# A routed two-layer kernel: route marks taken ahead of the copies, a weight split in seven pieces, tables one tile sooner, and loads behind the first gather

## The chip, the cores and the metric

The kernel runs on one core of a Trainium2 chip. The metric is device time in microseconds (us) of one execution. One further execution is profiled, and all rows below come from it: TensorE is PE (its weight loads PEld), VectorE is DVE, ScalarE is ACT, GpSimd is POOL and SyncE is SP. SP here only issues DMAs. POOL issues DMAs too, above all the indirect ones that scatter rows.

## The reference

Three steps on 14336 tokens of 192 numbers (4 x 3584 tokens, float32):

1. A causal convolution: each of 8 heads (24 columns each) mixes a token with the six before it, with softmax weights of its own.
2. A first expert layer: a token whose skip score is positive goes to the one of 8 experts with the highest logit, and becomes `x + gate * relu(x @ w1[e]) @ w2[e]`, with the hidden size 1024. Other tokens pass unchanged.
3. A second expert layer over all tokens: the expert is that whose normalized embedding is nearest, and the result is `gate * relu(x @ w1[e]) @ w2[e]`.

```python
logits = xc @ w_gate
e_idx = np.argmax(logits, axis=1)
...
h = np.maximum(xc[mask] @ w1[e], 0.0)
y[mask] = gate_w[mask, None] * (h @ w2[e])
```

Products are made to near float32 exactness: each operand is a high part (rounded to fp32r) and a low part (the rest), and the products that matter are summed. Whoever reads `hi` and `lo` in names reads these parts.

## The kernel before, in words

**Stage one** walks over 8 groups of 14 blocks of 128 tokens. In step k (0 to 7) of group g, PE convolves head k of the group g+1, transposes two blocks of group g, and forms the router scores of two blocks of step k-2. ACT copies convolved rows out of PSUM (`evacuate`) and makes the high part of each transposed block (`copy` of ACT), DVE makes the low part (`copy` of DVE, two instructions, lines 1613 and 1615). PE may transpose step k only when DVE has copied step k-2.

When all scores of group g-1 are there, DVE finds each token's expert and place while group g runs: `mark_scores` (line 1627 on), `mark_codes` (1640 on), `mark_buckets` (1650 on), then PE counts places in `positions`, and `place` (1669 on) writes the row numbers. ACT's `exponentials` gives the gates. Only then may POOL scatter the group: 14 indirect DMAs (line 1495), which put each row into its expert's bucket in HBM. Each engine runs its instructions in the order in which they are written; a wait holds all that is behind it.

In group 6 (`WEIGHTS`), DVE and ACT also split the first expert's weights, 3 instructions each: ACT at step 2 (`split_high`, lines 428 and 432), DVE at step 5 (`split_low1`, `split_low2`, lines 443 and 449).

**The first layer** runs in tiles of 256 rows. Four tiles come ahead of the loop (two each of expert 0 and 1); their rows are read back by SP as soon as the first six groups are scattered (`load_ahead`, line 1398), so that they do not wait for the last two. In a tile, PE makes the first product (line 1118, four quarters q), transposes the next tile's rows (1099), then makes the second product (1129, 1134). ACT and DVE turn each quarter into `h_hi` and `h_lo` (631, 875), DVE adds up the result (`finished`), and marks and places the rows of the tile before for layer two (`mark_row`, `place_row`).

Which expert a tile of the loop has is known only from **tables** that DVE makes: `rows_dve` (where each tile's rows begin) and `infos_dve` (its expert). POOL's first gather of a loop tile (line 467) waits for `rows_dve`, for all 112 scatters of stage one, and for the buffer. Meanwhile SP reads the rows of the second layer's three early tiles (line 1424, into `work`) and then the third expert's weights (lines 408 to 411).

**The second layer** is a similar loop; the change does not touch it, apart from the time at which its early rows are read.

## Time and profile before

| | |
|---|---|
| three executions | 1155.73, 1174.14 and 2098.83 us, median 1174.14 |
| profiled execution | 1153.14 us, of which the span is 1151.6 |
| PE busy | 1095.3 us (95%) |
| DVE busy | 764.4 us (66%) |
| ACT busy | 559.4 us (49%) |
| POOL busy | 467.4 us (41%) |
| chain that ended last | PE 76%, DVE 12%, issue 6%, DMA 2%, POOL 1% |

A matmul's busy time is modelled, so 95% does not say that PE runs at its peak. The chain is followed back from the last instruction; it passes PE almost throughout, but in the first 220 us it also passes DVE, POOL and DMA, and that is where the change acts. Times in rows are counted from the start of the span. The granted clock in the windows is TensorE's, as a share of its full 2.4 GHz: 0.50 is its lower level, 1.2 GHz.

### The profile page before, as it was taken

Reading aid. Unit: us, or ns where it says so; the run is one execution under the profiler, and the core shown is the slowest. Engines: PE = TensorE matmul, PEld = TensorE weight load, DVE = VectorE, ACT = ScalarE, POOL = GpSimd, SP = SyncE. Lnnn points to the kernel's source line nnn. Section 1 sums busy time; section 2 is a strip of 40 time slices with the busy share of each in tenths; the row PEclk is TensorE's granted clock in tenths of the full one; section 3 lists DMA queues with packets and bytes.
Section 4 is the critical chain, followed back from the end, with each engine's and each line's share of the span. In section 5 each row is a group of like instructions: output and inputs, shape, how many; then the busy total and the mean of one; then the engine's idle time right before and its main releaser. Section 6 shows DMA issues by size and latency. Waiting matters only on the chain.

```text
span 1151.6 us, 28235 instructions
## 1 busy us (share of the span) xinstructions
PE 1095.3 (95%) x8172; PEld 1052.9 (91%) x8173; DVE 764.4 (66%) x2242; ACT 559.4 (49%) x1524; POOL 467.4 (41%) x592
## 2 busy tenths in 40 slices
PE   5999969899999999999889999999999999999996
PEld 3878759799999999998889999999999999999996
DVE  6566768777777777777575656656566565565553
ACT  2444524334352534343355656656565565565553
POOL 1077777212121212121234544445445454454443
PEclk9999959999999999999899999999999999999998
DMA  5455355413313223133033131314113113111111
GB/s 168 137 179 169 109 169 174 128 36 93 100 31 100 68 64 96 30 105 92 24 100 114 53 106 47 113 49 112 49 42 113 49 43 113 49 47 49 49 49 39
DMA packets 63797, 99.43 MB, mean 86 GB/s; under 512 B 10147, under 2 KB 49786, under 8 KB 63632
## 3 DMA queue, kind: packets, MB, share of 16 engines
q1 hardware_dynamic: 42000, 48.28, 15.0%
q0 software_dynamic: 21760, 50.69, 14.8%
q8 instruction: 20, 0.33, 0.1%
q14 instruction: 17, 0.14, 0.1%
HBM read 64.47 MB, written 34.97 MB: 86 GB/s over the span
## 4 chain that ended last, share of the span: by engine, by line
PE 76%; DVE 12%; issue 6%; DMA 2%; DVEq 1%; POOL 1%; ACT 1%; SPq 1%; POOLq 0%
PE ph L1118 32%; PE py L1129 21%; PE py L1134 10%; PE ph L1726 2%; PE ph L1727 2%; DVE h_lo L875 1%; DVE xrow L1589 1%; PE pt L1107 1%; DVE w1s L443 1%; DVE y_sum L935 1%; DMA xg<-bucket_rows 1%; POOL bucket_rows L1495 1%; PE py L1757 1%; PE py L1756 1%; PE pu L1147 1%
## 5 line engine op out<-in xcount | busy, mean ns | idle before, releaser
L1129 PE MATMUL py<-w2s,h_hi 128*128 128x384 f32 x1472 | 440.8, 363 | 0.5 <-DVE h_lo L875 0.5
L1118 PE MATMUL ph<-xa_hi,w1s 128*128 128x256 f32 x1472 | 388.5, 285 | 6.5 <-issue 4.4
L631 ACT ACTIVATE h_hi<-ph 128x512 fp32r<-128x512 f32 x368 | 218.2, 593 | 313.1 <-PE ph L1118 311.7
L1134 PE MATMUL py<-w2s,h_lo 128*128 128x192 f32 x1472 | 346.2, 256 | 1.9 <-DVE h_lo L875 1.7
L875 DVE SCALAR_TENSOR_TENSOR h_lo<-ph,h_hi 128x512 fp32r<-128x512 f32 x368 | 249.2, 689 | 124.5 <-ACT h_hi L631 111.4
L1118 PE MATMUL ph<-xb,w1s 128*128 128x256 f32 x1472 | 294.9, 281 | 0.0
L1118 PEld LDWEIGHTS ph<-xa_hi,w1s 128*128 128x128 f32 x1472 | 279.7, 190 | 7.8 <-issue 5.7
L1134 PEld LDWEIGHTS py<-w2s,h_lo 128*128 128x128 f32 x1472 | 278.7, 191 | 2.3 <-issue 2.3
L1129 PEld LDWEIGHTS py<-w2s,h_hi 128*128 128x128 f32 x1472 | 270.8, 189 | 1.9 <-issue 1.0
L1118 PEld LDWEIGHTS ph<-xb,w1s 128*128 128x128 f32 x1472 | 227.4, 190 | 0.0
L1118 PE MATMUL ph<-xa_lo,w1s 128*128 128x256 f32 x736 | 207.2, 281 | 0.0
L477 POOL DMA_INDIRECT bucket_rows<-yrow,idx_out x66 | 65.0, 985 | 282.7 <-DVE idx_out L922 272.3
L1495 POOL DMA_INDIRECT bucket_rows<-xrow,idx_row x112 | 112.8, 1007 | 83.2 <-DVE xrow L1678 50.0
L1118 PEld LDWEIGHTS ph<-xa_lo,w1s 128*128 128x128 f32 x736 | 140.0, 190 | 0.0
L552 POOL DMA_INDIRECT out_rows<-work,idx_tok x118 | 124.0, 1051 | 37.8 <-issue 34.3
L538 POOL TENSOR_TENSOR g_nrm<-g_sqr,half 128x2 f32<-128x2 f32 x56 | 40.5, 722 | 193.6 <-ACT work L689 193.6
L707 ACT ACTIVATE y_part<-py,g_gate 128x192 f32<-128x192 f32 x118 | 49.7, 422 | 141.1 <-PE py L1129 141.0
L1030 DVE SCALAR_TENSOR_TENSOR work<-py,g_gate,y_part 128x192 f32<-128x192 f32 x118 | 48.0, 417 | 92.3 <-ACT y_part L707 91.9
L467 POOL DMA_DIRECT2D xg<-bucket_rows x89 | 52.2, 587 | 57.1 <-issue 57.1
L697 ACT ACTIVATE g_exp<-xg,g_bia,g_scl 128x8 f32<-128x8 f32 x112 | 43.1, 385 | 13.2 <-DVE g_bia L1015 10.0
L471 POOL DMA_DIRECT2D xg_rest<-bucket_rows x58 | 44.0, 758 | 2.1 <-issue 0.4
L1511 ACT ACTIVATE xrow<-ph 128x672 f32<-128x672 f32 x32 | 23.5, 733 | 40.8 <-PE ph L1727 39.6
(264 smaller groups left out, 1539.0 us busy)
## 6 DMA issues: line engine op xcount, KB each, us to landing
xg<-bucket_rows POOLq DMA_DIRECT2D x89, 202.0 KB, 2.8
w2raw<-in_moe_w SPq DMA_DIRECT2D x16, 768.0 KB
w1raw<-in_moe_w SPq DMA_DIRECT2D x16, 512.0 KB
w1raw<-in_moe_w SPq DMA_DIRECT2D x32, 256.0 KB
work<-in_x SPq DMA_DIRECT2D x4, 1440.0 KB, 8.1
work<-in_x SPq DMA_DIRECT2D x4, 1344.0 KB, 8.1
bucket_rows<-fill SPq DMA_DIRECT2D x24, 202.0 KB, 3.4
xg_rest<-bucket_rows POOLq DMA_DIRECT2D x58, 64.0 KB, 2.7
```

The lines of the kernel that those rows point to most:

```text
L467: pool.dma_start(xg[:, u, :, :].rearrange("p s r -> p (s r)"), rows[bass.ds(at, TILE), :].rearrange("(p s) r -> p (s r)", s=SUB)) \
L471: pool.dma_start(xg_rest[:, u, :].rearrange("p (s c) -> p s c", s=SUB), rows[bass.ds(at, TILE), P:D].rearrange("(p s) c -> p s c", s=SUB)) \
L477: pool.indirect_dma_start(out=rows, out_offset=bass.IndirectOffsetOnAxis(ap=idx_out[:, par, s:s + 1], axis=0), in_=yrow[:, par, s, :], in_ ...
L552: pool.indirect_dma_start(out=out, out_offset=bass.IndirectOffsetOnAxis(ap=idx_tok[:, par, s:s + 1], axis=0), in_=y_out[par][:, s, :], in_ ...
L631: act.activation(h_hi[:, 2 * q:2 * q + 2, :], ph[q][:, :].rearrange("p (c t) -> p c t", c=2), ACT.Relu).then_inc(layers[l]["h_high"], 1)
L707: act.activation(y_part[:, s, :], py[s][:, D:2 * D], ACT.Copy, scale=g_gate[:, s:s + 1]).then_inc(L["y_scaled"], 1)
L875: dve.scalar_tensor_tensor(h_lo[:, 2 * q:2 * q + 2, :].rearrange("p c t -> p (c t)"), ph[q][:, :], 0.0, h_hi[:, 2 * q:2 * q + 2, :].rearra ...
L1030: ins = dve.scalar_tensor_tensor(y_out[T.par][:, s, :], py[s][:, 0:D], g_gate[:, s:s + 1], y_part[:, s, :], ALU.mult, ALU.add)
L1118: ins = pe.matmul(to, w, v[:, :], start=n == 0, stop=n == len(parts) - 1)
L1129: return pe.matmul(py[s][:, 0:2 * D], h_hi[:, f, t], w2s[:, slot, f, :, :].rearrange("p c d -> p (c d)"), start=f == 0, stop=f == FC - 1)
L1134: return pe.matmul(py[s][:, 0:D], h_lo[:, f, t], w2s[:, slot, f, 0, :], start=False, stop=False)
L1495: pool.indirect_dma_start(out=rows, out_offset=bass.IndirectOffsetOnAxis(ap=idx_row[:, r, t:t + 1], axis=0), in_=xrow[r][:, t, :], in_offs ...
```

## The change

Stage one: `mark_scores` and `mark_codes` of the group before now stand ahead of the copy of step 0, `mark_buckets` behind it, `positions` and `place` at step 2 instead of 4, `exponentials` at step 0 instead of 2. The first expert's weights are split in seven pieces, one to a step, on both engines. First layer: `rows_dve` moves from tile two (before its marks) to the end of tile one. SP waits for the loop's first gather before it reads the early rows and the third expert's weights.

```diff
@@ -321,6 +321,7 @@
         e_pad = sem("early_padding_stored")
         w_raw = sem("weights_loaded")
         w_hi = sem("weights_high")
+        w_first = sem("first_weights_high")
         w_one = sem("first_weights_split")
         w_ready = sem("weights_split")
         WP = 3
@@ -448,6 +449,36 @@
             dve.wait_ge(w_hi, expert * WP + WP)
             dve.tensor_tensor(t2[:, :, 1, :], w2raw[:, :, :], t2[:, :, 0, :].bitcast(fp32),
                               ALU.subtract).then_inc(w_ready, 1)
+
+        PIECES = ((0, 0), (0, 1), (1, 0), (1, 1), (0, 3), (3, 6), (6, FC))
+        assert len(PIECES) == STEPS
+
+        def piece_of_weights(k):
+            a, b = PIECES[k]
+            if k < 4:
+                f = slice(b * (F // 2), (b + 1) * (F // 2))
+                return w1raw[:, a, f], w1s[:, 0, 0, a, f], w1s[:, 0, 1, a, f]
+            return w2raw[:, a:b, :], w2s[:, 0, a:b, 0, :], w2s[:, 0, a:b, 1, :]
+
+        def piece_high(act, k):
+            raw, high, _ = piece_of_weights(k)
+            ins = act.activation(high, raw, ACT.Copy)
+            if k < STEPS - 1:
+                ins.then_inc(w_first, 1)
+            else:
+                ins.then_inc(w_hi, WP)
+
+        def piece_low(dve, k):
+            raw, high, low = piece_of_weights(k)
+            if k < STEPS - 1:
+                dve.wait_ge(w_first, k + 1)
+            else:
+                dve.wait_ge(w_hi, WP)
+            ins = dve.tensor_tensor(low, raw, high.bitcast(fp32), ALU.subtract)
+            if k == 3:
+                ins.then_inc(w_one, 1)
+            if k == STEPS - 1:
+                ins.then_inc(w_ready, 1)
 
         def next_due(engine, l, k):
             return engine.value_load(tile_info[l][0:1, 1, bass.ds(k, 1)], min_val=0, max_val=E + SECOND * E)
@@ -963,8 +994,6 @@
                 par = j % 2
                 chain = Chain(dve, L["chain"], (j - 1) * LINKS[0])
                 low_parts(j)
-                if j == 2:
-                    rows_dve(dve, 0, step)
                 mark_row(dve, j, par, chain)
                 if j == 1:
                     split_low2(dve, 1, 1)
@@ -972,6 +1001,8 @@
                     dve.wait_ge(L[f"scattered{par}"], j // 2 * (16 * SUB))
                 finished(j, par, chain)
                 place_row(dve, j, par, chain)
+                if j == 1:
+                    rows_dve(dve, 0, step)
                 if j == 2:
                     infos_dve(dve, 0, step)
 
@@ -1419,6 +1450,7 @@
             for k in range(XR):
                 sp.wait_ge(a_sc[k], SCAT * len(range(k, NG, XR)))
             sp.wait_ge(e_pad, 16 * EARLY)
+            sp.wait_ge(layers[0]["loaded0"], 16)
             for t in range(EARLY):
                 at = E * CAP + t * TILE
                 sp.dma_start(x_early[t].rearrange("p s r -> p (s r)"),
@@ -1538,11 +1570,12 @@
                     if g + 1 < NG and k % 2 == 1:
                         evacuate(g + 1, k // 2)
                     copy(g, k)
-                    if k == 2 and g > 0:
+                    if k == 0 and g > 0:
                         exponentials(g - 1)
-                    if g == WEIGHTS and k == 2:
-                        act.wait_ge(w_raw, 16 * NW)
-                        split_high(act, 0)
+                    if g == WEIGHTS:
+                        if k == 0:
+                            act.wait_ge(w_raw, 16 * NW)
+                        piece_high(act, k)
                 if g + 1 < NG:
                     evacuate(g + 1, STEPS // 2)
 
@@ -1680,23 +1713,21 @@
 
             for g in range(NG):
                 for k in range(STEPS + 1):
+                    if k == 0 and g > 0:
+                        route = Chain(dve, a_rt, (g - 1) * ROUTE)
+                        mark_scores(g - 1, route)
+                        mark_codes(g - 1, route)
                     if k < STEPS:
                         copy(g, k)
                     if k == 0 and g > 0:
-                        route = Chain(dve, a_rt, (g - 1) * ROUTE)
-                        mark_scores(g - 1, route)
-                    if k == 1 and g > 0:
-                        mark_codes(g - 1, route)
+                        mark_buckets(g - 1, route)
                     if k == 2 and g > 0:
-                        mark_buckets(g - 1, route)
-                    if k == 4 and g > 0:
                         if g - 1 == NG - 1 - TAIL:
                             dve.wait_ge(a_pos, g)
                             ahead_dve(dve)
                         place(g - 1)
-                    if g == WEIGHTS and k == 5:
-                        split_low1(dve, 0, 0)
-                        split_low2(dve, 0, 0)
+                    if g == WEIGHTS and k >= 1:
+                        piece_low(dve, k - 1)
             route = Chain(dve, a_rt, (NG - 1) * ROUTE)
             mark_scores(NG - 1, route)
             x_low(dve, 0, 1)
@@ -1785,7 +1816,7 @@
                         convolve(g + 1, k)
                     if k < STEPS:
                         transposes(g, k)
-                    if k == 4 and g > 0:
+                    if k == 2 and g > 0:
                         positions(g - 1)
                     if g == 0 and k == 2:
                         pe.wait_ge(c_rw, 7)
```

**DVE, group 1 of stage one, steps 0 to 2** (`tail`, `rt_dif`: scores of group 0; `xT_lo`, `xT_b`: a copy; `hot`, `run`: buckets; `rt_take`: start of `place`). Before:

```order
L1615 TENSOR_TENSOR xT_b<-pt,xT_b 64x256
L1627 TENSOR_REDUCE tail<-py 128x238
L1632 TENSOR_SCALAR rt_do<-tail 128x14
L1633 TENSOR_REDUCE rt_max<-tail 128x28
L1634 TENSOR_TENSOR rt_dif<-tail,rt_max 128x224
L1613 TENSOR_TENSOR xT_lo<-pu,xT_hi 128x256
L1615 TENSOR_TENSOR xT_b<-pu,xT_b 64x256
L1640 SCALAR_TENSOR_TENSOR rt_hot<-rt_dif,rank 128x224
```

Now:

```order
L1660 TENSOR_REDUCE tail<-py 128x238
L1665 TENSOR_SCALAR rt_do<-tail 128x14
L1666 TENSOR_REDUCE rt_max<-tail 128x28
L1667 TENSOR_TENSOR rt_dif<-tail,rt_max 128x224
L1673 SCALAR_TENSOR_TENSOR rt_hot<-rt_dif,rank 128x224
L1677 TENSOR_REDUCE rt_rank<-rt_hot 128x28
L1678 SCALAR_TENSOR_TENSOR rt_mix<-rt_rank 128x14
L1680 TENSOR_TENSOR rt_mix<-rt_mix,rt_do 128x14
L1646 TENSOR_TENSOR xT_lo<-pt,xT_hi 128x256
```

The marks no longer stand behind the first copy, and only three copies (steps 0, 1, 2) are left between the scores and the end of `place`, where there were five, the first of them ahead of the marks.

**DVE, between tile one's places and tile two's low parts** (`idx_out`: end of `place_row`; `h_lo`: low parts of tile two; `s_cnti` to `tile_at`: `rows_dve`). Before, the low parts come first:

```order
L922 TENSOR_SCALAR idx_out<-y_at 128x2
L875 SCALAR_TENSOR_TENSOR h_lo<-ph,h_hi 128x512 x3
L882 TENSOR_TENSOR yT_lo<-pu,yT_hi 128x256
L883 TENSOR_TENSOR yT_b<-pu,yT_b 64x256
L875 SCALAR_TENSOR_TENSOR h_lo<-ph,h_hi 128x512
L864 TENSOR_TENSOR xa_lo<-pt,xa_hi 128x256
L870 TENSOR_TENSOR xb<-pt,xb 64x256
L774 TENSOR_SCALAR s_cnti<-s_cnt 128x8
```

Now the 15 table instructions stand ahead of them (the last three shown):

```order
L829 TENSOR_REDUCE tile_row<-jumps 128x71
L830 SCALAR_TENSOR_TENSOR tile_row<-iota_row,tile_row 128x71
L833 TENSOR_SCALAR tile_at<-tile_row 128x71
L906 SCALAR_TENSOR_TENSOR h_lo<-ph,h_hi 128x512 x3
L913 TENSOR_TENSOR yT_lo<-pu,yT_hi 128x256
L914 TENSOR_TENSOR yT_b<-pu,yT_b 64x256
```

So PE's second product of tile two, which reads `h_lo`, now stands behind the tables, and its count of tile two's marks no longer does by itself.

## Rows read from the trace of the kernel before

**Rows 1.** windows: length; PE, PEld, DVE, ACT, POOL busy; granted clock, DMA share, GB/s

```profile
76.00:93.00 17.00, 16.61 (x105) 13.45 (x104) 11.70 (x33) 7.59 (x21) 12.95 (x14) 1.00 0.53 165
...
147.00:158.00 11.00, 8.58 (x38) 7.39 (x38) 7.33 (x21) 3.07 (x11) 8.56 (x9) 0.50 0.80 238
...
172.00:178.00 6.00, 5.72 (x29) 5.72 (x30) 4.17 (x12) 1.62 (x3) 4.62 (x5) 0.55 0.36 88
...
207.00:219.00 12.00, 7.72 (x65) 7.52 (x66) 10.57 (x39) 4.00 (x9) 3.15 (x4) 1.00 0.88 222
```

**Rows 2.** timeline of POOL: start, length, engine, line, operation, idle before

```profile
55.17 1.15 POOL L1495 DMA_INDIRECT bucket_rows<-xrow,idx_row  x1 [49.40 <-DVE xrow L1678]
...
164.06 0.97 POOL L1495 DMA_INDIRECT bucket_rows<-xrow,idx_row  x1 [0.30 <-issue]
...
202.11 0.97 POOL L477 DMA_INDIRECT bucket_rows<-yrow,idx_out  x1 [0.30 <-issue]
...
209.06 0.59 POOL L467 DMA_DIRECT2D xg<-bucket_rows  x1 [4.69 <-issue]
```

**Rows 3.** the chain that ended last, in order of time: start, length, what

```profile
166.80 2.70 DMA xg<-bucket_rows
...
209.06 7.54 DMA xg<-bucket_rows
```

**Rows 4.** timeline of PE, the last scores of group 0

```profile
40.88 0.26 PE L1757 MATMUL py<-rs_b,xT_b 128*128 128x36 f32 x1
```

**Rows 5.** timeline of DVE, group 1: first copy, first mark, end of place

```profile
43.48 0.42 DVE L1613 TENSOR_TENSOR xT_lo<-pt,xT_hi 128x256 fp32r<-128x256 f32 x1 [3.81 <-ACT xT_b L1517]
...
44.37 0.65 DVE L1627 TENSOR_REDUCE tail<-py 128x238 f32<-128x476 f32 x1
...
53.99 0.24 DVE L1678 RECIPROCAL xrow<-rt_den 128x14 f32<-128x14 f32 x1
```

**Rows 6.** timeline of POOL while DVE splits weights

```profile
143.99 1.51 POOL L1495 DMA_INDIRECT bucket_rows<-xrow,idx_row  x1 [0.30 <-issue]
145.80 2.50 POOL L1495 DMA_INDIRECT bucket_rows<-xrow,idx_row  x1 [0.30 <-issue]
```

**Rows 7.** timeline of DVE, split of the first weights

```profile
143.43 2.36 DVE L443 TENSOR_TENSOR w1s<-w1raw,w1s 128x1024 fp32r<-128x1024 f32 x2
145.71 1.75 DVE L449 TENSOR_TENSOR w2s<-w2raw,w2s 128x1536 fp32r<-128x1536 f32 x1
```

**Rows 8.** tile w1raw, the split by DVE: ns min/median/max, first, last start

```profile
L443 DVE TENSOR_TENSOR w1s<-w1raw,w1s x32: 1216/1222/1227, 143.4 to 1015.1; 128x1024 f32 x26, 128x1024 fp32r<-128x1024 f32 x6
```

**Rows 9.** timeline of PE, groups 6 and 7 and tile zero

```profile
148.37 0.37 PE L1755 MATMUL py<-rs_a,xT_hi 128*128 128x36 f32 x1 [4.01 <-DVE xT_b L1615]
...
166.56 0.38 PE L1757 MATMUL py<-rs_b,xT_b 128*128 128x36 f32 x1
169.54 0.48 PE L1099 MATMUL pt<-ident,xg 128*128 128x128 f32 x1 [2.60 <-DMA xg<-bucket_rows]
```

**Rows 10.** timeline of DVE, tiles one and two

```profile
197.99 0.17 DVE L922 TENSOR_SCALAR idx_out<-y_at 128x2 int32<-128x2 f32 x1
...
203.32 0.17 DVE L774 TENSOR_SCALAR s_cnti<-s_cnt 128x8 int32<-128x8 f32 x1
...
207.28 0.20 DVE L802 TENSOR_SCALAR tile_at<-tile_row 128x71 int32<-128x71 f32 x1
```

**Rows 11.** timeline of PE, tiles two and three

```profile
201.48 0.42 PE L1129 MATMUL py<-w2s,h_hi 128*128 128x384 f32 x1
...
209.23 0.18 PE L1166 MATMUL pu<-hot,not_before_b 128*128 128x16 bf16 x1 [2.26 <-DVE run L907]
...
216.64 0.33 PE L1099 MATMUL pt<-ident,xg 128*128 128x128 f32 x1 [2.04 <-DMA xg<-bucket_rows]
```

**Rows 12.** timeline of SP's queue

```profile
206.12 0.35 SPq L408 DMA_DIRECT2D w1raw<-in_moe_w  x1
```

**Rows 13.** timeline of ACT, split of the third weights

```profile
241.43 2.00 ACT L428 ACTIVATE w1s<-w1raw 128x1024 f32 x2
```

## The prediction

> **What bounds the kernel now.** I read the windows first. In stage one PE is busy 16.61 of 17 us at full clock, and POOL issues 14 scatters in the same 17 us [rows 1]: two engines at their limit side by side. In POOL's timeline the reader is to see one long queue: the first scatter starts at 55.17, after 49.40 us of idle time that ended with DVE's `place` of group 0, and from there to the first scatter of layer one at 202.11 there is only the 0.30 us of issue between two scatters [rows 2]. A scatter costs 1.28 us of POOL (0.97 and 0.30), a group of 14 costs 17.9 us, a little more than PE needs for a group. So POOL never waits again, and whatever it ends, it ends at a time fixed by its start. The 84th scatter, the last of the first six groups, starts at 164.06 [rows 2]; SP's read of tile zero's rows follows at 166.80 and takes 2.70 [rows 3]; PE had its last scores at 166.56 and waited 2.60 us for that read [rows 9]. **POOL's queue sets the start of layer one, and its start sets the queue.**
>
> The next place is tile three. PE waited 2.26 us for tile two's marks, held up by the tables on DVE, and 2.04 us for the loop's first gather [rows 11]. That gather was issued at 209.06 [rows 2], 1.6 us after the tables' end at 207.48 [rows 10], and took 7.54 us [rows 3], because the DMA engines were 88% busy in that window [rows 1] with the weight loads that SP issued from 206.12 on [rows 12] and the early rows before them. The first read, in a quieter stretch, took 2.70 for the same 202 KB.
>
> **The change part by part.**
>
> *Marks ahead of copies.* PE's last scores of group 0 end at 40.88 + 0.26 = 41.14 [rows 4]. DVE then sat until the first copy of group 1 at 43.48, and began the marks at 44.37 behind it; `place` ended at 53.99 + 0.24 = 54.23 [rows 5]. Those 9.86 us hold the marks, the places and four copies of 0.89 us each (43.48 to 44.37). Now marks start at about 41.2, and three copies stand between: 9.86 - 0.89 = 8.97, end at 50.2. POOL starts **4.0 us** sooner, at about 51.2. PE's `positions` at step 2 must not hold it: buckets end at about 46.5, PE is through the transposes of step 2 at about 46.2, a stall of some 0.3 us in a group, which I let PE carry since POOL's 17.9 is longer than PE's 17.0. `exponentials` moves with it and is done long before `place` reads it. Later groups keep their margin: each `place` moves by the same 4 us as POOL.
>
> *Weights in pieces.* In group 6 PE stood 4.01 us behind DVE's split [rows 9] and its clock fell to half afterwards (0.50 in 147 to 158 [rows 1]). The work itself is 2.36 + 1.75 us on DVE [rows 7]; in pieces of 512 to 576 columns I estimate 0.69 us each, from 1.22 us for 1024 and 1.75 for 1536, 4.7 us in all. Spread over steps of 2.2 us in which DVE's copy needs 0.89, most of it is hidden; group 6 takes PE about 18.8 us instead of 22.4. This is worth nothing by itself: PE then only waits longer for tile zero's rows. What it can give is on POOL. Two scatters, started inside DVE's split, took 1.51 and 2.50 us instead of 0.97, 2.07 too much [rows 6], and each ended shortly after a DVE instruction did [rows 7]. So a scatter that starts during a split instruction is held until its end. With pieces of 0.69 and a scatter each 1.28 us the mean hold per piece is 0.69² / (2 x 1.28) = 0.19 us, 1.3 for seven. Gain **0.8 us**; bounds: 2.1 if no scatter starts in a piece, minus 2.7 if each piece holds one for its whole length (4.8 - 2.07). I take the mean because the two rhythms (2.2 and 1.28 us) are not tied.
>
> The Trainium skill (SBUF — State Buffer, Who interferes with whom) says that of VectorE's instruction with two SBUF inputs and GpSimd's, the first to start keeps the shared port and the other blocks fully. By that the pieces could be held in turn by scatters of 0.97 us; the row speaks against it here: all 32 splits took 1216 to 1227 ns [rows 8]. The same section says that tensor_tensor takes only the port's read side while descriptors are written, which would make the stretch no fault of the split; the sum would then lose these 0.8 us or gain 2.1, and the trace, with its ends matching, leans to the lock.
>
> So tile zero's rows are there 4.8 us sooner, at about 164.7 instead of 169.5.
>
> *Tables in tile one.* `rows_dve` takes 207.48 - 203.32 = 4.16 us [rows 10] and stood between tile two's low parts and its marks. Now it follows `idx_out` at 198.16 [rows 10] (times of before, all shifted alike), and ends at 202.3. Queued behind it on DVE are tile two's `h_lo`, `yT`, `xb` parts and marks; who waits is PE. Its second product of tile two started at 201.48 [rows 11] and can now start at about 203.0; its scores wait for the `yT` parts until 205.0; together a stall of about 2.3 us. The marks are ready at 208.3, while PE reaches them at 209.1. So the stall of 2.26 [rows 11] goes, and one of equal size comes: **0**, with bounds of -1 and +1 us.
>
> *Loads behind the gather.* The gather now waits for POOL's own queue: the two scatters of layer one from 202.11 on [rows 2] end at 204.4, and the last stage-one scatters have landed by then. It is issued at about 205.8, takes 2.7 to 3.5, and lands at 209. If loads were not the cause and it still took 7.54, it would land at 213.3. PE asks for it at 214.6 (216.64 - 2.04) [rows 11]; either way the 2.04 us are gone. Next late is DVE: `infos_dve` still stands ahead of tile three's low parts, and PE's scores there wait about 0.8 us for `yT`. Gain **1.2 us**. The third weights are issued some 5 us later than 206.12 [rows 12], read by ACT at 241.43 [rows 13]: covered by 30 us; without that cover each us late would be one on PE. The second gather runs beside those loads, and has 11 us until tile five asks for it.
>
> **The sum.** 4.0 + 0.8 + 0 + 1.2 = 6.0 us. From tile four on the same order runs on the same engines, so all of it should arrive at the end. The profiled execution took 1153.14: 1147.1. It lies 2.6 us under the lowest of the three timed runs (1155.73, which gives 1149.7) and 21 under their median of 1174.14, which is a run of scatter rather than of this sum. I state 1148.4.
>
> **Rivals.**
>
> *PE's side of stage one becomes the bound.* PE is nearly full [rows 1] and now waits for the buckets at step 2. With pitches of 17.5 us and the last group at half clock, as it ran before (148 to 166.9), its last scores end at 165 to 166 and not 161. Then PE comes after the rows. Gain 3.5 to 4.5 in all: 1149.2 (1148.6 to 1149.6). For it: long gaps in group 7, whose marks now precede all copies. Against: POOL's slower pitch gives PE 0.5 us more room in each group.
>
> *Pieces hold scatters.* If nearly each piece holds one, POOL loses 2.7 and the sum is 4.0 - 2.7 + 1.2 = 2.5: 1150.6. Decides if more than five of seven are hit.
>
> *Slower: the clock falls in tile two.* The granted clock fell to 0.50 across PE's wait of 4.01 us and stayed at 1.00 across waits of 2.26 and 2.04 [rows 1, 9, 11]. Now two stalls (1.5 and 0.9 us) lie within 4 us, inside a product. If the clock falls there and is down until tile three's first product ends, the remaining 4.3 us of tile two's second product and 5.3 us of the first product after it double: +9.6 - 6.0 = 3.6 slower, 1156.7. It decides from a joint stall near 4 us, that is if the tables take 1.6 us longer than they did. Against: PE works between the two.
>
> *More than forecast.* If the clock is up when tile zero starts (before: 0.55 in 172 to 178 [rows 1]), its first product saves another 2.5 us, and if no piece holds a scatter 1.3 more: 1143.3. Against: PE idles about 3 us ahead of it.
>
> *It does not do what it says.* Should POOL's start move but `place` of a later group come late, POOL would show waits on DVE again and the 4.0 us melt to 1 or 2; this is priced with the pieces.
>
> **How the numbers follow.** Forecast 0.60, PE's side 0.15, pieces or a late place 0.08, slower 0.07, more 0.10. No case lies 2% (23 us) off, which is about what a measurement of this kernel can tell from no change; only the scatter of runs, with 1174.14 as the median before, leaves 0.08 for faster and 0.03 for slower, 0.89 within. The range: 1142 takes in the best case, and 1168 (1174.14 - 6.0) the case that the middle run is again one like the middle one before, which lay 1.6% up; this reaches over the slower rival too.
>
> **What would show it.** POOL's first scatter at 51 to 52, no later waits on DVE, its 84th at 159 to 160; PE's first transpose of tile zero at 164 to 165.5 after a wait of 2 us or more; seven DVE splits near 0.69 us; in group 6 no PE wait over 1 us; tile two's second product behind `h_lo` by 1 to 2 us; no wait of PE for the loop's first gather, which lands in about 3 us; ACT's third split without a wait. The prediction is wrong if POOL starts sooner but tile zero does not, or if the 6 us are gone again before tile six.

## The result, and the profile after

The changed kernel takes **1147.99 us** (median of 4 runs, 1146.46 to 1150.63) against 1165.51 for the kernel before (1155.73, 1156.88, 1174.14 and one outlier of 2098.83). The ratio, without the disturbed runs, is **0.9934, interval 0.9909 to 0.9958**: faster by 0.66%, clearly apart from no change, and under the 2% from which a kernel counts as faster here. The profiled execution took 1146.46 with a span of 1144.9, where that of before had 1153.14 and 1151.6: 6.7 us less in both. The ratio above rests on two runs of the kernel before. Two later comparisons of the same two kernels, against 27 and 21 runs of it, gave 0.9965 (0.9942 to 0.9987) and 0.9947 (0.992 to 0.9974), medians 5.9 and 6.9 us apart.

The forecast was 1148.4 in a range of 1142 to 1168, with 0.89 on "within 2%" and 0.08 on "faster by over 2%". Time and range held. The step that failed is that of the resolution: the forecast took 2% (23 us) for about what a measurement can tell from no change, and so put a gain of 6 us under no change, where the comparison tells 0.25% to either side. Three of the steps under the sum failed as well, in what they named as the cause: that the pieces pay on POOL, that tile zero waits for its rows, and that everything after stage one shifts alike.

**Where the 6.7 us are.** I compare the start of each tile's first product on PE in the two traces:

| start of | before | after | gain so far | its source |
|---|---|---|---|---|
| tile zero | 172.28 | 168.16 | 4.12 | stage one |
| tile one | 184.78 | 179.67 | 5.11 | clock in tile zero |
| tile three | 209.34 | 204.10 | 5.24 | the tables, moved |
| tile four | 222.46 | 216.17 | 6.29 | no wait for the first gather |
| tile five | 234.97 | 228.29 | 6.68 | tile four |
| layer change | 549.03 | 542.48 | 6.55 | |
| end | | | 6.7 | |

**POOL.** Timeline of POOL after the change; columns are start, length, engine, line, operation, idle before it. The first row answers to the first of [rows 2], the last to its second:

```profile
51.24 1.15 POOL L1527 DMA_INDIRECT bucket_rows<-xrow,idx_row  x1 [45.47 <-DVE xrow L1711]
...
145.28 1.00 POOL L1527 DMA_INDIRECT bucket_rows<-xrow,idx_row  x1 [0.31 <-issue]
146.59 1.30 POOL L1527 DMA_INDIRECT bucket_rows<-xrow,idx_row  x1 [0.30 <-issue]
...
149.48 1.14 POOL L1527 DMA_INDIRECT bucket_rows<-xrow,idx_row  x1 [0.30 <-issue]
...
158.62 0.97 POOL L1527 DMA_INDIRECT bucket_rows<-xrow,idx_row  x1 [0.30 <-issue]
```

The queue starts 3.93 us sooner, and its 84th scatter 5.44 us sooner: in between, the two held scatters of [rows 6] (2.07 us too long together) have become two of 1.30 and 1.14 (0.50 too long). On DVE the pieces lie like this:

```profile
143.19 0.69 DVE L477 TENSOR_TENSOR w1s<-w1raw,w1s 128x512 fp32r<-128x512 f32 x1
...
144.68 0.76 DVE L477 TENSOR_TENSOR w2s<-w2raw,w2s 128x576 fp32r<-128x576 f32 x1
...
146.28 1.23 DVE L477 TENSOR_TENSOR w2s<-w2raw,w2s 128x576 fp32r<-128x576 f32 x2
```

The scatter of 1.30 is the one that started inside a piece with another right behind it; the one at 145.28 started in the last 0.16 us of a piece and lost 0.03.

**PE.** The same rows as [rows 9], after the change:

```profile
151.65 0.45 PE L1772 MATMUL pt<-ident,xrow 128*128 128x128 f32 x1 [2.98 <-DVE xT_b L1648]
...
165.21 0.38 PE L1788 MATMUL py<-rs_b,xT_b 128*128 128x36 f32 x1
165.43 0.47 PE L1130 MATMUL pt<-ident,xg 128*128 128x128 f32 x1
...
168.16 0.58 PE L1149 MATMUL ph<-xa_hi,w1s 128*128 128x256 f32 x1 [1.62 <-DVE xb L901]
```

The transposes of tile zero carry no wait. SP's read of its rows was issued at 161.15 (before at 166.80) and had landed by then; PE's own last scores end at 165.59 and set the time. (The read took 3.0 us, so it landed at about 164.2.) The 2.60 us of waiting of [rows 9] are gone, and with them the bound by POOL. In group 6 PE's longest wait is 0.64 us instead of 4.01; the wait of 2.98 is one of group 7, where DVE now does the marks ahead of the first copy.

The windows of the granted clock (columns: start and end, length; PE, PEld, DVE, ACT, POOL busy; granted clock, DMA share, GB/s):

```profile
140.00:150.00 10.00, 8.34 (x55) 6.59 (x54) 9.39 (x22) 5.95 (x17) 7.69 (x8) 1.00 0.53 160
150.00:155.00 5.00, 2.92 (x14) 2.38 (x15) 4.54 (x14) 1.15 (x4) 3.78 (x5) 0.57 1.05 315
155.00:160.00 5.00, 5.00 (x27) 4.82 (x25) 3.37 (x11) 1.37 (x5) 3.78 (x5) 0.50 0.56 185
...
165.00:170.00 5.00, 3.38 (x15) 2.88 (x16) 4.04 (x13) 1.24 (x5) 3.89 (x4) 0.50 0.25 86
170.00:178.00 8.00, 8.00 (x62) 7.95 (x61) 6.66 (x20) 5.38 (x10) 6.05 (x7) 0.93 0.35 103
...
200.00:212.00 12.00, 11.56 (x93) 11.23 (x93) 10.57 (x38) 3.88 (x9) 3.16 (x4) 1.00 0.71 195
```

Group 6 now runs at the full 2.4 GHz, group 7 at 1.2 GHz as before; the clock came back while tile zero's first product ran (0.93 in 170 to 178, where [rows 1] have 0.55 in 172 to 178). The first 30 of that product's 40 matmuls took 5.13 us instead of 6.11: the 1.0 us between the first two rows of the table.

**Tiles two and three.** PE's waits there, all of them over 0.3 us, where [rows 11] have 2.26 and 2.04:

```profile
197.89 0.41 PE L1160 MATMUL py<-w2s,h_hi 128*128 128x384 f32 x1 [1.46 <-DVE h_lo L906]
...
199.85 0.25 PE L1190 MATMUL pu<-rs_a,yT_hi 128*128 128x16 f32 x1 [0.58 <-DVE yT_b L914]
...
211.53 0.25 PE L1190 MATMUL pu<-rs_a,yT_hi 128*128 128x16 f32 x1 [0.44 <-DVE yT_b L914]
```

and POOL's and SP's side:

```profile
200.46 0.59 POOL L498 DMA_DIRECT2D xg<-bucket_rows  x1 [0.86 <-issue]
```

```profile
203.27 2.14 SPq L1456 DMA_DIRECT2D work<-bucket_rows  x3
205.73 0.35 SPq L409 DMA_DIRECT2D w1raw<-in_moe_w  x1
```

The gather went out at 200.46 and landed in 2.7 us, SP's early rows followed it at 203.27 and the third weights at 205.73. PE does not wait for the gather at all.

### The profile page after: what moved, and what is told of

Its sections match the earlier page's. It is cut to its first block, busy times and chain, and to the rows that moved or that the text cites. A ratio compares the mean times of both kernels' runs of the same rounds, so it can differ in the third digit from the quotient of the medians.

```text
span 1144.9 us, 28244 instructions
## 1 busy us (share of the span) xinstructions
PE 1093.2 (95%) x8172; PEld 1051.0 (92%) x8173; DVE 765.1 (67%) x2246; ACT 558.9 (49%) x1528; POOL 466.6 (41%) x592
## 4 chain that ended last, share of the span: by engine, by line
PE 79%; DVE 13%; issue 4%; DVEq 2%; POOL 0%; DMA 0%; ACT 0%; POOLq 0%
PE ph L1149 33%; PE py L1160 22%; PE py L1165 10%; PE ph L1757 2%; PE ph L1758 2%; DVE h_lo L906 2%; PE py L1788 1%; DVE xrow L1622 1%; PE pt L1138 1%; PE py L1787 1%; DVE y_sum L966 1%; DVE w1s L444 1%; PE py L1786 1%; PE pu L1190 1%; PE pu L1192 1%
```

## The experiments

Each kernel is the changed one with the edit shown, timed beside the kernel before on the same chip. A shift against the changed kernel means its first profiled execution (span 1144.9), which was not taken beside these kernels. The changed kernel's own ratio moved by 0.3% from one comparison to the next (0.9934, 0.9965, 0.9947), so ratios that differ by less decide nothing, and the argument rests on where the tiles start.

### Stage one: which half brings the 4.1 us?

Theory A: PE's queue and POOL's queue both stand close behind each other at tile zero, so marks ahead and pieces are only worth their sum together. Rival, the prediction's: POOL's queue alone sets tile zero.

**One piece again.** All splits of the first weights at one step on each engine (ACT's at step 2, not shown, and DVE's at step 5):

```diff
...
-                    if g == WEIGHTS and k >= 1:
-                        piece_low(dve, k - 1)
+                    if g == WEIGHTS and k == 5:
+                        split_low1(dve, 0, 0)
+                        split_low2(dve, 0, 0)
```

> The changed kernel with the first expert's weights split in one go again (ACT at step 2 and DVE at step 5 of group 6). Theory A (both queues bound tile zero: POOL's scatters and PE's scores; the earlier marks help only POOL, the pieces only PE): POOL still starts at 51.2, but PE stands 4 us in group 6 and ends its scores at 167 or later, so tile zero's first product starts at 170 to 171.5 instead of 168.16 and nearly all of the 4.1 us is gone, the whole 1.5 to 3 us slower than the changed kernel. Rival B (POOL alone sets tile zero, as the prediction had it): tile zero starts within 0.8 us of 168.16 and the time is the changed kernel's.

Measured: 1151.94 us, ratio 0.9983 (0.996 to 1.0006). Tile zero starts at 169.97, 1.81 later than with pieces.

```profile
144.01 1.77 POOL L1527 DMA_INDIRECT bucket_rows<-xrow,idx_row  x1 [0.30 <-issue]
146.09 2.50 POOL L1527 DMA_INDIRECT bucket_rows<-xrow,idx_row  x1 [0.30 <-issue]
```

```profile
148.65 0.26 PE L1786 MATMUL py<-rs_a,xT_hi 128*128 128x36 f32 x1 [2.11 <-DVE xT_b L1647]
...
153.39 0.45 PE L1772 MATMUL pt<-ident,xrow 128*128 128x128 f32 x1 [2.99 <-DVE xT_b L1647]
...
169.97 0.58 PE L1149 MATMUL ph<-xa_hi,w1s 128*128 128x256 f32 x1 [1.62 <-DVE xb L901]
```

The long holds are back, 1.77 and 2.50 us. But tile zero is again without a wait for its rows: what delays it is PE's own wait of 2.11 us in group 6. The pieces pay through PE, not through POOL. The size was not as expected: PE stood 2.11 us and not 4, and 1.81 of the 4.12 us are gone, not nearly all. Most of the rest of this kernel's lost time is the clock, which fell in tile two (see below).

**Marks behind the copies again,** pieces kept (`exponentials` and `positions` two steps later as before, too):

```diff
-                    if k == 0 and g > 0:
-                        route = Chain(dve, a_rt, (g - 1) * ROUTE)
-                        mark_scores(g - 1, route)
-                        mark_codes(g - 1, route)
                     if k < STEPS:
                         copy(g, k)
+                    if k == 0 and g > 0:
+                        route = Chain(dve, a_rt, (g - 1) * ROUTE)
+                        mark_scores(g - 1, route)
+                    if k == 1 and g > 0:
+                        mark_codes(g - 1, route)
...
```

> The changed kernel with marks, buckets, places, exponentials and positions in their old steps; the seven pieces stay. Theory A: POOL starts at 55.2 again, its scatters of six groups end 1 to 2 us sooner than in the kernel before since the pieces hold it less, tile zero's first product starts at 170.5 to 171.5, the whole 2 to 3.5 us slower than the changed kernel. Rival C (PE alone sets tile zero): PE's scores end at 161 to 165 and tile zero starts at 168 or sooner although POOL starts late.

Measured: 1157.03 us, ratio 1.0009 (0.9987 to 1.0032): the whole gain is gone. Tile zero starts at 172.02, 3.86 later than with both (somewhat later than the 170.5 to 171.5 expected) and only 0.26 sooner than in the kernel before. Another 3.2 us went with the clock in tile two (see below).

```profile
55.13 1.15 POOL L1527 DMA_INDIRECT bucket_rows<-xrow,idx_row  x1 [49.35 <-DVE xrow L1711]
```

```profile
169.28 0.47 PE L1130 MATMUL pt<-ident,xg 128*128 128x128 f32 x1 [5.46 <-DMA xg<-bucket_rows]
```

Here PE waits 5.46 us for the rows, as the prediction said of pieces alone. Against the kernel before, tile zero gains 2.31 us with the marks alone, 0.26 with the pieces alone and 4.12 with both: the two queues meet there, as theory A has it.

### Tiles two to four: tables and loads

Theory D: with the tables in tile one the gather leaves ahead of the loads by itself, so SP's wait adds nothing. Rival, the prediction's wording: the loads must be held behind it. For these kernels I read the time from one tile's first product to the next, which leaves out what stage one and tile zero do.

**SP does not wait for the gather:**

```diff
-            sp.wait_ge(layers[0]["loaded0"], 16)
```

> The changed kernel without SP's wait for the loop's first gather; the tables stay in tile one. Theory D (either half of the edit is enough): the gather is issued at about 200.5, takes 6 to 8 us beside the loads, lands by 208.5, PE asks at 209.5: no wait of PE, tile four starts within 0.3 us of 216.17. Rival E (SP's wait is what frees PE): the gather lands after 209.5 and tile four starts 0.5 to 2 us later.

Measured: 1151.28 us, ratio 0.9963 (0.9943 to 0.9983). The gather leaves at 200.78, takes 8.1 us beside the loads, and PE waits for it nowhere. It landed at about 208.9, and the changed kernel's PE asks for these rows at 209.34, so at full clock there would have been some 0.4 us to spare (an estimate across two executions). Tile three is nevertheless 4.72 us late, of which 1.54 were there at tile one, and the windows say why:

```profile
200.00:204.00 4.00, 3.42 (x18) 3.19 (x17) 3.77 (x14) 0.00 (x0) 0.59 (x1) 0.71 0.99 270
204.00:208.00 4.00, 4.00 (x17) 4.00 (x16) 0.49 (x4) 0.00 (x0) 0.00 (x0) 0.50 0.99 219
```

In 204 to 208 PE is busy all the time but does 17 matmuls, where after the change it did 36: the clock fell to 1.2 GHz in tile two, which the changed kernel's did not. The missing wait of SP is not needed for that: four kernels that keep it lost the clock there too (see "The clock in tile two").

**Tables back in tile two,** SP's wait kept:

```diff
+                if j == 2:
+                    rows_dve(dve, 0, step)
                 mark_row(dve, j, par, chain)
...
-                if j == 1:
-                    rows_dve(dve, 0, step)
```

> The changed kernel with the tables back in tile two, ahead of its marks; SP's wait stays. Theory D: the gather is issued at about 204, takes 3 us and lands at 207, so PE waits for it nowhere; the stall of 2.3 us stands ahead of tile three again in place of 2.0 us inside tile two; tile four starts within 0.5 us of 216.17. Rival F (the tables' place matters by itself): tile four starts 1 us or more later.

Measured: 1148.87 us, ratio 0.9941 (0.9923 to 0.996), the changed kernel's within either interval. One wait of the old kind returned,

```profile
204.70 0.18 PE L1197 MATMUL pu<-hot,not_before_b 128*128 128x16 bf16 x1 [2.38 <-DVE run L938]
```

in place of the two of 1.46 and 0.58 us, and no wait for the gather. The gather, issued at 204.53, took 2.8 us. Tile four is 0.80 us late (expected within 0.5), tile five 1.22, of which 0.64 were there at tile one already.

**Both old** (stage one's part of the change alone; the two edits above together):

> The changed kernel with both the tables in tile two and the loads not held back. The stage-one part alone is left: tile zero's first product at 168.2 as in the changed kernel, PE waits some 2 us for the first gather again, tile four starts 1 to 1.8 us later than 216.17, the whole 1 to 2 us slower than the changed kernel. If it is under 0.5 us slower, the second half of the change was worth nothing and the gain after tile zero came from elsewhere (the clock).

Measured: 1153.32 us, ratio 0.9969 (0.9945 to 0.9992), beside a second measurement of the changed kernel on the same chip:

> The changed kernel once more, on the same chip as the next three: 0.9934 of the kernel before within 0.002, tile zero's first product within 0.3 us of 168.16, and its first product again in its 5.1 us at half clock.

which gave 1149.51 us, 0.9965 (0.9942 to 0.9987): in time the two can't be told apart (the ratio was expected within 0.002 of 0.9934 and is 0.0031 off). Against expectation PE waits nowhere for the gather; tile four is 1.93 us late, of which 1.71 were there at tile one. The steps between the tiles' first products, in us, say how much is left for the second half of the change:

| from tile | before | both old | tables old | changed (three profiles) |
|---|---|---|---|---|
| zero to one | 12.50 | 12.81 | 12.34 | 11.51, 12.09, 11.71 |
| two to three | 13.64 | 13.57 | 13.58 | 13.51, 13.49, 13.68 |
| three to four | 13.12 | 12.24 | 12.17 | 12.07, 12.06, 12.09 |
| four to five | 12.51 | 12.52 | 12.54 | 12.12, 12.13, 12.11 |

The step from three to four is the surprise: with tables and loads both as in the kernel before, 0.88 of its 1.05 us are there. The forecast wait for the gather (2.04 us of [rows 11]) is gone without either edit. Timelines of POOL, SP and PE in this kernel, the times to landing of the two gathers of POOL, and a window of the clock:

```profile
196.23 0.97 POOL L1526 DMA_INDIRECT bucket_rows<-xrow,idx_row  x1 [0.30 <-issue]
...
205.58 0.59 POOL L498 DMA_DIRECT2D xg<-bucket_rows  x1 [5.81 <-issue]
...
210.65 0.58 POOL L498 DMA_DIRECT2D xg<-bucket_rows  x1
```

```profile
199.13 1.29 SPq L1455 DMA_DIRECT2D work<-bucket_rows  x3
200.74 0.35 SPq L409 DMA_DIRECT2D w1raw<-in_moe_w  x1
```

```profile
212.33 0.27 PE L1130 MATMUL pt<-ident,xg 128*128 128x128 f32 x1
```

```profile
DMA to landing us min/median/max: 3.2/4.7/6.3
```

```profile
206.00:208.00 2.00, 2.00 (x10) 2.00 (x11) 1.83 (x10) 0.00 (x0) 0.17 (x1) 0.50 1.00 241
```

The longest of the landing times, 6.3 us, is the first gather's; 3.2 is that of the second, at 210.65. So the loads still stand in its way: it took 2.7 and 2.8 us in the two kernels above whose SP waits. It landed at about 211.9, just ahead of PE, which asked for the rows at 212.33. Three shifts closed the 2.04 us. The gather left 3.5 us sooner than in the kernel before (209.06); it took 1.2 us less than the 7.54 of [rows 3]; and PE asked only 2.3 us sooner, because its clock was at half from about 205.2 to 208.6 and put 1.2 us into tile three's first product (an estimate: from its start to PE's asking it took 6.47 us here and 5.24 in the changed kernel). At full clock PE would have waited an estimated 0.8 us. That would hardly have shown at tile four: with the loads held and the tables in tile two, PE asks without delay and then has 6.94 us to tile four, where this kernel has 5.77, and the whole step is 12.17 against 12.24.

Why it took less is argued, not shown: the sooner the third weights leave ahead of an unheld gather, the shorter it took (0.07 us ahead: 8.1 us; 2.94 ahead, in the kernel before: 7.54; 4.84 ahead: 6.3). The lead grew because the two hang on different queues. SP's early rows wait for the last scatter of stage one, which came 4.6 us sooner (196.23; before 200.83), and they left 4.45 us sooner, the weights behind them 5.4 (before 206.12, [rows 12]). The gather waits for the tables, which began 3.5 us sooner, as the tiles did (199.84; before 203.32, [rows 10]).

What is left for tables and loads is 0.1 to 0.2 us at tile four and 0.4 at tile five, 0.6 from tile one to tile five. The 0.4 come with the tables in tile one: the kernel without SP's wait has 12.12 there too. SP's wait shortens the gather (2.7 us against 6.3 and 8.1) but shows no gain in any step.

### The clock in group 7

With PE's queue as the bound of tile zero, its half clock from 150 to 170 stood in the way. Theory C (G in the first two expectations): the wait of 2.98 us in group 7 makes the clock fall; without it tile zero would come sooner.

**Copies first in group 7 alone,** marks at its steps 1 to 3, places at step 5:

```diff
-                    if k == 0 and g > 0:
+                    if k == 0 and 0 < g < NG - 1:
                         route = Chain(dve, a_rt, (g - 1) * ROUTE)
                         mark_scores(g - 1, route)
                         mark_codes(g - 1, route)
...
```

> The changed kernel, but in the last group (7) copies come first and marks, buckets and places of group 6 follow at steps 1 to 5, as in no other group. Theory G (the marks ahead of copy 0 made PE idle 2.98 us in group 7, the clock fell in that idle time, and half clock made PE the bound of tile zero): PE has no wait over 1 us in group 7, the clock stays at 1.00 until the scores end at 160 to 162, PE then waits for the rows until 163.9, tile zero's first product at 166.6 instead of 168.16, the whole 1 to 1.6 us faster. Rival H (group 7 is too light, the clock falls there anyway): scores end at 164 to 165.5, tile zero's start moves by under 0.8 us.

Measured: 1153.2 us, ratio 0.9964 (0.9942 to 0.9985). The wait shrank to 1.28 us and the clock fell all the same (0.54 in 150 to 155, then 0.50):

```profile
150.03 0.30 PE L1780 MATMUL pt<-ident,xrow 128*128 128x128 f32 x1 [1.28 <-DVE xT_b L1648]
...
164.41 0.48 PE L1130 MATMUL pt<-ident,xg 128*128 128x128 f32 x1 [1.07 <-DMA xg<-bucket_rows]
```

Tile zero comes 1.01 us sooner, now again bound by its rows, where the theory had 1.6 and the rival under 0.8. From tile one to tile 30 it is 0.7 to 1.0, and behind the layer change 3 us are lost in this execution, by a wait of 2.39 us for a DMA and the clock after it.

**Idle matmuls in group 7.** Two in each of steps 1 to 7; then nine in the gap alone (`FILLERS = (0, 0, 9, 0, 0, 0, 0, 0)`); then nine there and one in each of the next five steps:

```diff
...
+                    elif k > 0:
+                        for i in range(FILLERS):
+                            pe.matmul(ph[(FILLERS * k + i) % 4][:, 0:GT * HC], band[:, 0, 0:P],
+                                      xin[0][:, 1:GT + 1, 0:HC], start=True, stop=True)
                     if k < STEPS:
                         transposes(g, k)
```

> The changed kernel with two idle-work matmuls (a band times old input, into banks of PSUM that nobody reads before they are overwritten) in each step 1 to 7 of the last group, where PE otherwise convolves. Their results are not used. Theory G: PE stays busy, the clock stays at 1.00 through group 7, its scores end by 163, tile zero starts at 166.6 to 167.2 and its first product takes 3.6 to 5 us instead of 5.1; the whole 1.5 to 4 us faster. Rival H2 (the clock falls in the wait ahead of tile zero or at the 2.98 us idle all the same): half clock in 150 to 165, the filler's own 0.6 to 1.2 us a step lie on PE's path, the scores end at 168 or later, the whole 2 to 8 us slower.

Measured: 1147.07 us, ratio 0.9927 (0.9896 to 0.9958). The clock dips to 0.93 and 0.73 and is at 1.00 from 160 on. Tile zero starts 1.43 us late, PE being busy with the idle matmuls, but runs at full clock: tile one is 0.09 late, the end 0.03. What the clock gives, the idle matmuls take. The theory's number for tile zero (166.6 to 167.2) missed, and so did the rival's 2 to 8 us slower.

> Nine idle matmuls (bf16, 336 columns, results unused) fill the one long PE gap of group 7 (2.98 us in the changed kernel, up to 151.65); an earlier kernel's took 0.28 to 0.33 us each, so they take 2.6 to 2.9 us of it and nothing of the path. Theory C (the gap itself lets the clock fall, and the fall makes PE bind tile zero): clock 1.00 or nearly so from 150 to 170, scores end by 163, PE waits 1 to 2 us for tile zero's rows (SP's read stays at 161 to 161.5, landing at 164.2), first product of tile zero at 167 to 167.3 at full clock, tile one's first product 1.5 to 2.2 us sooner than the changed kernel's 179.67, and that to the end. Rival: the clock falls in group 7 whatever fills one gap, because the short waits behind it suffice; then tile one stands within 0.3 us of 179.67.

Measured: 1149.67 us, ratio 0.9933 (0.9907 to 0.9959). The gap is more than full. The nine take 5.25 us and not 2.6 to 2.9, since each shows as two rows of 0.29 us, and the next transposes start at 153.73 where the changed kernel has 151.65:

```profile
148.64 5.25 PE L1819 MATMUL ph<-work,h_hi 128*128 128x336 f32 x18
153.73 0.27 PE L1773 MATMUL pt<-ident,xrow 128*128 128x128 f32 x1
```

The clock holds across it; then PE, at full clock, catches up, waits elsewhere, and the fall comes there:

```profile
158.83 0.30 PE L1773 MATMUL pu<-ident,xrow 128*128 128x128 f32 x1 [1.55 <-DVE xT_b L1649]
```

```profile
155.00:160.00 5.00, 3.45 (x32) 3.38 (x31) 4.25 (x13) 1.81 (x7) 3.83 (x4) 0.97 0.64 206
160.00:165.00 5.00, 5.00 (x25) 4.89 (x26) 1.83 (x5) 0.78 (x3) 3.89 (x4) 0.50 0.60 165
```

Tile zero gains 0.76 us; its first product now runs at half clock for longer (0.79 in 170 to 178), and tile one is 0.59 late. Theory C misses its number: the fall is not removed but moved by some 9 us. With twice the filling that the gap needs this is no clean test of it: a filling of 3 us was not run.

> As the kernel before it, with one more idle matmul in each of the next five steps of group 7. Theory C: the same 1.5 to 2.2 us at tile one, less up to 5 x 0.3 us where PE still binds behind the gap; if the clock holds in the one and not in the other, tile one tells it by about 1.5 us. Rival (the fall comes whatever is filled): tile one at 179.7 to 181.

Measured: 1149.29 us, ratio 0.9925 (0.9906 to 0.9945). The clock holds until past 160; then PE waits 2.02 us for the rows of tile zero and it falls there (0.86 in 160 to 165, 0.50 in 165 to 170). Tile one is 1.37 late.

> The changed kernel again beside these two, for the direct comparison: 0.993 to 0.997 of the kernel before. If the clock stays at full level in its tile two (194 to 212 us), as in its two earlier profiles, tile three's first product stands at 204.1 to 204.9; if it falls there as in three of the variants, at 207.5 to 208.

Measured: 1150.24 us (1146.44 to 1155.19), ratio 0.9947 (0.992 to 0.9974); tile three at 204.59, with the clock at 1.00. The last two variants overlap with it. The one with idle matmuls in all steps was timed beside the second measurement of the changed kernel (1147.07 against 1149.51), and the intervals overlap there too. All three medians lie under that of the changed kernel beside them, by 0.6 to 2.4 us: a small gain is neither shown nor excluded.

### The clock in tile two

No kernel was made for this; the profiles show it. PE's waits in tile two, what its clock did there, and the time from tile two's first product to tile three's:

| kernel | waits in tile two, us | clock, 200 to 208 | tile two to three, us | clock in tile zero, 172 to 178 |
|---|---|---|---|---|
| changed | 1.46, 0.58 | 1.00 | 13.51 | 1.00 |
| changed, second | 0.18, 1.04, 0.57 | 1.00 | 13.49 | 0.94 |
| changed, third | 0.24, 1.19, 0.58 | 1.00 | 13.68 | 1.00 |
| copies first in group 7 | 1.38, 0.56 | 1.00 | 13.56 | 1.00 |
| idle matmuls in seven steps | 0.18, 1.03, 0.58 | 1.00 | 13.48 | 1.00 |
| no wait of SP | 1.31, 0.58 | 0.71, 0.50 | 16.69 | 0.80 |
| splits in one piece | 1.74, 0.35 | 0.70, 0.50 | 16.53 | 0.81 |
| marks behind | 1.57, 0.57 | 1.00, 0.59 | 16.72 | 0.55 |
| nine idle matmuls | 1.59, 0.58 | 0.58, 0.56 | 16.82 | 0.89 |
| nine and five | 1.11, 0.57 | 0.64, 0.51 | 16.63 | 0.85 |

The length of the waits does not separate the two groups: 1.46 kept the clock and 1.11 lost it. A fall costs 3.0 to 3.3 us, nearly half of what the change brings. The last column does separate them: where the clock was back early in tile zero (0.94 or more in 172 to 178) it held in tile two, and where it was back later (0.89 or less) it fell. The two kernels with the tables in tile two split the same way on one and the same wait of 2.38 us: kept after 0.93, lost after 0.79. The kernel before does not follow it (0.55, and kept across its 2.26). The pattern was found afterwards and no kernel moved that moment alone, so it is a lead and not a cause.

A second such place lies behind the layer change, some 390 us later. There the third profile of the changed kernel waits 2.75 us for a DMA at 591.79 where the first waits 1.21 for DVE at 589.70, then has the clock at 0.66 in 590 to 595 (the first 1.00), and ends 3.3 us after the first, though only 0.36 behind it at tile ten. The second profile has such a wait too (2.67 us at 588.86, clock 0.75 in 590 to 595) and still ends only 0.7 us behind the first, since between 543 and 581 it had gained 3.7 us on it, with the clock at 0.96 in 540 to 590 where the first has 0.90. What decides in a given execution whether the clock falls stays open.

The timed runs bear out that the clock goes with the time. Of the changed kernel's 24, the 17 with a mean granted clock of 0.982 to 0.985 took 1146.4 to 1151.0 us, the six with 0.976 to 0.978 took 1154.0 to 1155.5, and one at 0.980 took 1151.5. By estimate, 0.007 less in the mean is 16 us more at half clock, which costs about 8 us: the size of that distance. Where those runs lost it is not known, as only one execution of each set has a profile. None of the seven runs with the tables in tile two took over 1150.1 us or had a clock under 0.982, where seven of the changed kernel's 24 took 1151.5 or more; too few to say that this place of the tables is the safer one.

## Why the prediction was right and wrong, point by point

**Resolution (failed: the step that turned 6 us into no change).** "About what a measurement of this kernel can tell from no change" was put at 2%, from three runs shown, one of which was 1174.14. With 21 to 28 runs of the kernel before beside each set of experiments, that kernel lay between 1152.1 and 1163.2, and the intervals of the ratios were 0.2 to 0.3% wide to either side. A gain of 6 us was resolvable, and the forecast of 6.0 was in itself a forecast of faster. The 0.89 on "within 2%" held to the letter, but 2% is not the line between a gain and none.

**Marks ahead (right in size).** POOL 4.0 us sooner, at 51.2: measured 3.93, at 51.24; `place` ended at 50.29 (50.2). `positions` did take its wait on PE, 0.49 to 0.84 us in a group, where some 0.3 was reckoned.

**Pieces (failed).** The step said "this is worth nothing by itself" and let its whole price be POOL's. The first clause held (0.26 us with the old marks); that PE "then only waits longer for tile zero's rows" did not, once the marks were ahead: with them the pieces are worth 1.81 us, all of it PE's. The POOL term was mis-sized too: holds of 0.50 us were left where 1.3 were reckoned, a gain of 1.57 instead of 0.8, since only two of seven pieces had a scatter start inside, and one of these in its last 0.16 us (0.36 us for both; with the marks behind it was four pieces, and 0.75 us). None of it reached tile zero: SP's read went out 5.65 us sooner, PE came 4.1 us sooner.

**Tile zero's rows at 164.7 (right for them, wrong for PE).** The sentence that POOL's queue sets the start of layer one held for the kernel before and no longer for the changed one. The read landed at about 164.2; PE arrived at 165.43. The rival "PE's side of stage one becomes the bound", with 0.15, is what happened, with its mark (last scores at 165 to 166: 165.59) and its sign in the profile (a wait of 2.98 us in group 7). It had priced the whole at 3.5 to 4.5 us. That fits tile zero's gain of 4.12 and not the whole, 6.7, because it left out the clock and what follows.

**The clock in tile zero (missed in the forecast).** The gain of 1.0 us (0.4 and 0.8 in the other two profiles of the changed kernel) from a clock that came back sooner stood only in the case "more than forecast", priced at 2.5. The argument against that case was that PE idles ahead of tile zero; with PE as the bound there was no such idle time. This and the missing 0.7 us of stage one nearly cancel, so that 6.0 forecast and 6.7 measured agree better than their parts: that is luck.

**Tables in tile one (right).** One stall of 2.26 swapped for 2.04 in two parts; forecast 0 with bounds of 1 us. Second product behind `h_lo`: "by 1 to 2 us", 1.46. The 0.4 us that they give at tile four to five stood in no step.

**Loads behind the gather (right for the gather, wrong in what PE gains by it).** Held behind it, the loads leave it its 2.7 us, as the first read of [rows 3] had; unheld it took 6.3 and 8.1. That is the collision that the step named. Forecast for PE 1.2; measured 1.05 at tile four. But 0.88 of it come with neither tables nor loads moved. The reckoning took everything to shift alike ("times of before, all shifted alike"). In fact the weights moved 5.4 us, the gather 3.5 and PE's asking 2.3, partly by a fall of the clock, and so the wait closed although the gather still took 6.3 us.

**Slower: the clock falls in tile two (0.07).** In no profile of the changed kernel, but in five of its variants, with two waits that add to some 1.7 to 2.2 us and not the 4 us named as the point from which it decides. (In a sixth, with tables and loads old, it fell in the one wait of 2.38 us and cost next to nothing, since PE would have waited there anyway.) Its price was 3.0 to 3.3 and not 9.6: the clock was back within about 8 us. With 6.7 us gained the change would by estimate stay some 3.5 faster even so.

The Trainium skill (SBUF — State Buffer, "Who interferes with whom") has a VectorE instruction with two SBUF inputs contend with GpSimd's reads. The rows agree for the scatters (1.77 and 2.50 us under whole splits, 1.30 under a piece). DVE lost next to nothing: in the kernel before, the split at 143.43 started inside the scatter of 142.71 to 143.68 and, like all others, took its 1.22 us ([rows 8]).

The Trainium skill (TensorE: Matmul & The Clock Gate, "What's actually happening") says that the throttled clock is the default, which activity releases. The windows agree as far as they go: 0.50 from 155 to 170, and back while the first product ran. On what makes it fall they show only that waits of like length did it in one execution and not in another.

## What to carry to other kernels

Where two engines are both nearly full before a common start, cost an edit on each queue and take the later of the two: the pair can be worth more than the sum of its halves (0.26 and 2.31 alone, 4.12 together). Before saying what a measurement can tell, ask how its intervals are made; the spread of three single runs is not the interval of a comparison. Idle matmuls that hold TensorE's clock cost PE time of their own, and a filled gap can hand the fall to the next one: here 14 of them gave back 1.34 us and took 1.43, and nine in one gap moved the fall by some 9 us. When a wait disappears, look at all three of its times before naming the cause: when the transfer was issued, how long it took to land, and when it was asked for.

## What the runs showed of the hardware that I had not expected

- A fall of the granted clock can be moved by filling the gap ahead of it: from 150 to about 160 with nine idle matmuls (5.25 us of them), and some 4 us further (to about 163.5) with five more.
- Two profiles of the same program stood 3 us apart at the end, by one wait (2.75 and 1.21 us) and the clock behind it; a third had the long wait too and ended 0.7 us from the first. A difference of 3 us between two single profiles of this kernel is therefore no evidence for an edit, unless the start of each tile shows where it arose.
- A held scatter ended 0.84 or 0.85 us after the DVE instruction did that it started in: at 148.30 after 147.46 ([rows 6] and [rows 7]), at 145.78 and 148.59 under the whole splits of the first experiment, at 150.62 after 149.77 below (under the scan below it was 0.78). Since a free one takes 0.97, all but the last 0.12 us or so of what was left of the instruction are added. So the scatter with 0.16 us of its piece left lost 0.03.
- POOL's scatters are held under other instructions of DVE with two inputs in SBUF, too, not only under splits. The one of 1.14 us at 149.48 started inside a mark of the routing, and with the marks behind the copies one of 1.38 inside a scan. After the change:

```profile
149.38 0.39 DVE L1673 SCALAR_TENSOR_TENSOR rt_hot<-rt_dif,rank 128x224 f32<-128x224 f32 x1
```

  and in the kernel with the marks behind:

```profile
118.29 0.66 DVE L1687 TENSOR_TENSOR_SCAN run<-restart,hot 128x240 bf16<-128x240 f32 x1
```

```profile
118.35 1.38 POOL L1527 DMA_INDIRECT bucket_rows<-xrow,idx_row  x1 [0.30 <-issue]
```

  A scatter that starts while such an instruction runs took 0.17 to 0.41 us longer in these places; the one at 150.93 (0.97 us) started inside a copy that has one input in PSUM and one in SBUF.
